# One program for sorting, experts and gated stage, with the first expert's w1 split inside the sorting stage

**Profile.** How to read it: one execution, slowest core, us unless ns; L and a number is a source line. 1 busy time by engine, 2 the same in 40 slices (tenths; PEclk the granted TensorE clock), 3 DMA queues, 4 the chain that set the end, 5 groups by cost and what they waited for, 6 DMA issues and landing times.

```text
span 1208.6 us, 20525 instructions
## 1 busy us (share of the span) xinstructions
PE 1163.4 (96%) x6960; PEld 999.7 (83%) x6960; DVE 462.9 (38%) x1006; ACT 496.7 (41%) x951; POOL 467.3 (39%) x544
## 2 busy tenths in 40 slices
PE   5999999999899799999999999999959999999998
PEld 4677677676697598989898998989859999898997
DVE  6777777777356421212121211212123131231211
ACT  4677676766551242334333333333342122231211
POOL 4766667664120244546464645555441000000000
PEclk9999999999999899999999999999979999999999
DMA  5332433421423534333333242324230201112000
GB/s 176 107 129 99 140 120 130 140 84 51 131 73 122 200 121 167 101 131 113 117 116 130 100 141 87 138 95 129 95 121 1 79 12 67 41 37 78 9 18 27
DMA packets 57234, 120.11 MB, mean 99 GB/s; under 512 B 10032, under 2 KB 18224, under 8 KB 57200
## 3 DMA queue, kind: packets, MB, share of 16 engines
q1 hardware_dynamic: 50400, 97.64, 23.7%
q0 software_dynamic: 6800, 22.03, 5.6%
HBM read 97.89 MB, written 21.76 MB: 99 GB/s over the span
## 4 chain that ended last, share of the span: by engine, by line
PE 64%; DVE 1%; DMA 1%; ACT 0%; issue 0%; SPq 0%; POOLq 0%; DVEq 0%; ACTq 0%
PE ps L1189 18%; PE ps L1201 18%; PE ps L1237 17%; PE ps L1251 8%; PE ps L1169 2%; PE ps L1212 1%; DMA k_w_raw<-y_scratch 0%; DVE e_w_lo L1368 0%; DMA y_scratch<-e_y_sb,e_dest 0%; DVE e_xT_lo L1362 0%; DVE k_w_raw L1389 0%; DVE e_xT_lo L1395 0%; SPq L1086 0%; ACT e_w_hi L1265 0%; ACT k_w_raw L1311 0%
## 5 line engine op out<-in xcount | busy, mean ns | idle before, releaser
L1120 POOL TENSOR_TENSOR e_w_lo<-k_w_raw,e_w_hi 128x512 fp32r<-128x512 f32 (+1 forms) x97 | 160.2, 1667 | 70.3 <-ACT e_w_hi L1265 69.4
L1189 PE MATMUL ps<-e_xT_hi,e_w_hi 128*128 128x312 f32 x512 | 157.8, 308 | 0.2 <-issue 0.2
L1189 PE MATMUL ps<-e_xT_lo,e_w_hi 128*128 128x312 f32 x512 | 157.4, 307 | 0.0
L1189 PE MATMUL ps<-e_xT_hi,e_w_lo 128*128 128x312 f32 x512 | 157.3, 307 | 0.0
L1377 DVE SCALAR_TENSOR_TENSOR e_hT_lo<-ps,e_hT_hi 128x312 fp32r<-128x312 f32 x128 | 61.8, 483 | 195.9 <-ACT e_hT_hi L1286 195.9
L504 DVE TENSOR_REDUCE neg_max<-ps 128x1 f32<-128x576 f32 x144 | 109.0, 757 | 63.6 <-PE ps L330 59.3
L1237 PE MATMUL ps<-e_xT_hi,e_w_hi 128*128 128x384 f32 x384 | 129.2, 337 | 1.6 <-DVE e_xT_lo L1395 1.6
L1237 PE MATMUL ps<-e_xT_hi,e_w_lo 128*128 128x384 f32 x384 | 129.0, 336 | 0.0
L1237 PE MATMUL ps<-e_xT_lo,e_w_hi 128*128 128x384 f32 x384 | 129.0, 336 | 0.0
L1201 PE MATMUL ps<-e_w_hi,e_hT_hi 128*128 128x512 f32 (+1 forms) x320 | 128.5, 402 | 0.0
L1201 PE MATMUL ps<-e_w_hi,e_hT_lo 128*128 128x512 f32 (+1 forms) x320 | 125.2, 391 | 0.0
(11 more groups left out here) (206 smaller groups left out, 2326.7 us busy)
## 6 DMA issues: line engine op xcount, KB each, us to landing
k_w_raw<-in_moe_w SPq DMA_DIRECT2D x18, 2048.0 KB, 8.4
a_q_raw<-in_q SPq DMA_DIRECT2D x15, 640.0 KB, 4.5
a_k_raw<-in_k SPq DMA_DIRECT2D x15, 576.0 KB, 5.6
k_w_raw<-y_scratch SPq DMA_DIRECT2D x10, 768.0 KB, 5.5
v_sb<-in_v SPq DMA_DIRECT2D x16, 352.0 KB, 2.8
k_raw<-x_scratch SPq DMA_DIRECT2D x18, 256.0 KB, 2.7
out<-e_x_rows SPq DMA_DIRECT2D x18, 256.0 KB, 2.0
x_scratch<-e_x_rows SPq DMA_DIRECT2D x16, 256.0 KB, 2.3
```

What stands on the lines that cost most here:

```text
L1120: nc.gpsimd.tensor_tensor(lo[:, c, :], raw[:, c, :], as_f32(hi[:, c, :]), ALU.subtract).then_inc(lo_sem, 1)
L1189: last = nc.tensor.matmul(ps[:, 2 * (f % 2) + half, 0:HALF], w[:, c, f * P:(f + 1) * P], x[:, c, cols], start=(c == 0 and r == 0), stop=(c ...
```

**Timings so far.**

| | us |
|---|---|
| median of 3 runs (lowest to highest) | 1210.99 (1210.58 to 1211.58) |
| profiled execution, its own time | 1210.36 |
| span of its trace | 1208.6 |
| PE busy | 1163.4 (96%) |
| DVE busy | 462.9 (38%) |
| ACT busy | 496.7 (41%) |
| POOL busy | 467.3 (39%) |
| mean granted TensorE clock | 0.985 |

**Reference program.**

```python
x = attention(q, k, v, tau)                        # 2304 x 512
noisy = x @ w_gate + log1p(exp(x @ w_noise)) * noise
top2, top2_w = two largest of noisy, softmax of the two
for e in range(8):
    out[mask] += top2_w * (relu(x[mask] @ w1[e]) @ w2[e])
a, b = out @ moe2_w1, out @ moe2_w2
return ((a * b) @ w3) @ w_out
```

**Patch.**

`routing` and `dense` no longer open a block of their own. Each returns five functions, one for each engine, and one block calls for every engine first that of `routing` and then that of `dense`, with no barrier between. All semaphores live as long as the whole kernel. `w1_hi` and `w1_lo` get memory of their own beside that of `routing`; the other buffers of `dense` lie over those of `routing` (`r_spare`, `r_val` and `r_tmp` and the held places of `wr` and `noise` are kept out of the overlay). ScalarE rounds the first w1 in `routing`, behind the sixth of its eight copies of w34; GpSimd subtracts the last quarter of it before it waits for the slot table; VectorE subtracts the other three quarters in one go behind the table, before it touches x. The rest of the diff is indentation and `m.sem` to `sems.sem`, left out here.

```diff
-def routing(nc, ps, ident, keep, x_dram, w34_dram, w1, w2):
+def routing(nc, ps, ident, keep, m, sems, x_dram, w34_dram, w1, w2):
...
-    with ExitStack() as ctx:
-        m = Mem(nc, ctx)
...
-        block = ctx.enter_context(nc.Block())
...
-        @block.gpsimd
-        def _(pool):
+    def gpsimd(pool):
...
+        pool.wait_ge(keep.w1_hi_done, DC)
+        nc.gpsimd.tensor_tensor(keep.w1_lo[:, DC - 1, :], keep.w1_raw[:, DC - 1, :], as_f32(keep.w1_hi[:, DC - 1, :]),
+                                ALU.subtract).then_inc(keep.w1_lo_done, 1)
         pool.wait_ge(slots_known, 1)
         nc.gpsimd.tensor_copy(keep.rows[:], keep.slot_token[:, 0:BLK]).then_inc(keep.rows_ready, 1)
...
-        @block.scalar
-        def _(act):
+    def scalar(act):
...
             for i in range(FC):
                 act.wait_ge(w34_done, i + 1)
...
                 nc.scalar.activation(w34_sb[i % WB], ps[:, 4 + i % 2, :], ACT.Copy).then_inc(w34_copied, 1)
+                if i == FC - 3:
+                    act.wait_ge(keep.w1_loaded, 16)
+                    for c in range(DC):
+                        nc.scalar.activation(keep.w1_hi[:, c, :], keep.w1_raw[:, c, :], ACT.Copy).then_inc(keep.w1_hi_done, 1)
...
+    return sync, gpsimd, tensor, scalar, vector
...
-def dense(nc, ps, ident, keep, x_dram, w1, w2, y_dram, w34_dram, out):
+def dense(nc, ps, ident, keep, m, sems, x_dram, w1, w2, y_dram, w34_dram, out):
...
-        w1_hi = m.sb("e_w1_hi", [P, DC, DFF], F32R)
-        w1_lo = m.sb("e_w1_lo", [P, DC, DFF], F32R)
+    w1_hi, w1_lo, w1_hi_done, w1_lo_done = keep.w1_hi, keep.w1_lo, keep.w1_hi_done, keep.w1_lo_done
...
-            low(0, DC - 1, w1_raw, w1_hi, w1_lo, w1_hi_done, w1_lo_done, DC)
...
             begin_at(act, y_copied, 1)
-            act.wait_ge(w1_loaded, 16)
             for b in range(BLK):
-                if b < DC:
-                    split_hi(0, b, w1_raw, w1_hi, w1_hi_done)
                 xT_high(0, b)
...
-            for b in range(BLK):
-                if b < DC - 1:
-                    dve.wait_ge(w1_hi_done, b + 1)
-                    nc.vector.tensor_tensor(w1_lo[:, b, :], w1_raw[:, b, :], as_f32(w1_hi[:, b, :]),
-                                            ALU.subtract).then_inc(w1_lo_first, 1)
-                xT_low(0, b)
+        for c in range(DC - 1):
+            dve.wait_ge(w1_hi_done, c + 1)
+            nc.vector.tensor_tensor(w1_lo[:, c, :], w1_raw[:, c, :], as_f32(w1_hi[:, c, :]),
+                                    ALU.subtract).then_inc(w1_lo_first, 1)
+        for b in range(BLK):
+            xT_low(0, b)
...
-                routing(nc, ps, ident, keep, x_dram, w34_dram, a["moe_w1"], a["moe_w2"])
-            dense(nc, ps, ident, keep, x_dram, a["moe_w1"], a["moe_w2"], y_dram, w34_dram, out)
+            keep.w1_hi, keep.w1_lo = (outer.enter_context(nc.sbuf_tensor(f"e_{x}", [P, DC, DFF], F32R))
+                                      for x in ("w1_hi", "w1_lo"))
...
+            with ExitStack() as early:
+                for held in (keep.wr, keep.noise):
+                    early.enter_context(nc.sbuf_tensor(f"held_{held.name}", list(held.shape), F32))
+                route = routing(nc, ps, ident, keep, Mem(nc, early), m, x_dram, w34_dram, a["moe_w1"], a["moe_w2"])
+            with ExitStack() as late:
+                apply = dense(nc, ps, ident, keep, Mem(nc, late), m, x_dram, a["moe_w1"], a["moe_w2"], y_dram, w34_dram, out)
+                block = late.enter_context(nc.Block())
...
+                @block.tensor
+                def _(pe):
+                    route[2](pe)
+                    apply[2](pe)
```

More of the change, by code:

```diff
@@ L962, in dense @@
-def dense(nc, ps, ident, keep, x_dram, w1, w2, y_dram, w34_dram, out):
+    x_in, x_loaded = keep.x_in, keep.x_loaded
+    xT = [keep.raw[1][:, i, :].rearrange("p (c t) -> p c t", c=DC) for i in range(2)]
+    logit = m.sb("r_logit", [P, TT, 2 * NE])
+    wr, noise_sb, w3_nat, wo_nat = keep.wr, keep.noise, keep.w3_nat, keep.w2_raw
+    w3T_hi = m.sb("r_w3T_hi", [P, FC, DFF], F32R)
+    w3T_lo = m.sb("r_w3T_lo", [P, FC, DFF], F32R)
+    wo_hi = m.sb("r_wo_hi", [P, FC, D], F32R)
+    wo_lo = m.sb("r_wo_lo", [P, FC, D], F32R)
@@ new lines, in routing @@
+    w34_sb = [keep.raw[1][:, 2 + i, :] for i in range(WB - XB)] + x_in
+    OH = 4
+    rev = m.sb("r_rev", [P, TT, NE])
+    rows_before = m.sb("r_rows_before", [P, P])
+    ones = m.sb("r_ones", [P, P])
+    iota_lo = m.sb("r_iota_lo", [P, P])
+    iota_u = m.sb("r_iota_u", [P, NU, NE])
+    dest1 = [m.sb(f"r_dest1_{i}", [P, TT]) for i in range(2)]
+    spare, val, tmp = keep.spare, keep.val, keep.tmp
+    work = [m.sb(f"r_work{i}", [P, TT, NE]) for i in range(6)]
+    small = [m.sb(f"r_small{i}", [P, TT]) for i in range(6)]
@@ new lines, in routing @@
+    hot = [m.sb(f"r_hot{i}", [P, TT, NE]) for i in range(2)]
+    both = m.sb("r_both", [P, TT, NE])
+    pad = 16
+    cum = [m.sb(f"r_cum{i}", [P, pad + TT, NE]) for i in range(2)]
+    ucum = [m.sb(f"r_ucum{i}", [P, 4 + NE]) for i in range(2)]
+    units = m.sb("r_units", [P, NE])
+    ubase = m.sb("r_ubase", [P, NE])
+    uwork = m.sb("r_uwork", [P, NU, NE])
+    urow = m.sb("r_urow", [P, NU])
+    slot_lo = [m.sb(f"r_slot_lo{i}", [P, TT]) for i in range(2)]
+    slot_blk = [m.sb(f"r_slot_blk{i}", [P, TT]) for i in range(2)]
@@ new lines, in routing @@
+    itmp = m.sb("r_itmp", [P, TT], I32)
+    slot_i = m.sb("r_slot_i", [P, TT], I32)
+    oh_lo = [m.sb(f"r_oh_lo{i}", [P, P]) for i in range(OH)]
+    oh_blk = [m.sb(f"r_oh_blk{i}", [P, LW]) for i in range(OH)]
+    pool_consts = sems.sem("r_pool_consts")
+    tri_step = sems.sem("r_tri_step")
+    w3T_done = sems.sem("r_w3T_done")
+    w3_hi = sems.sem("r_w3_hi")
+    w3_lo = sems.sem("r_w3_lo")
+    wo_hi_done = sems.sem("r_wo_hi_done")
+    wo_lo_done = sems.sem("r_wo_lo_done")
+    xT_done = sems.sem("r_xT_done")
@@ new lines, in routing @@
+    xT_copied = sems.sem("r_xT_copied")
+    logit_done = sems.sem("r_logit_done")
+    logit_copied = sems.sem("r_logit_copied")
+    step = sems.sem("r_step")
+    abs_done = sems.sem("r_abs_done")
+    exp_done = sems.sem("r_exp_done")
+    one_plus = sems.sem("r_one_plus")
+    ln_done = sems.sem("r_ln_done")
+    gap_done = sems.sem("r_gap_done")
+    gap_exp = sems.sem("r_gap_exp")
+    both_done = sems.sem("r_both_done")
+    rank_done = sems.sem("r_rank_done")
+    hot_done = sems.sem("r_hot_done")
@@ new lines, in routing, with sync @@
+    units_known = sems.sem("r_units_known")
+    slots_known = sems.sem("r_slots_known")
+    inv_done = sems.sem("r_inv_done")
+    w34_done = sems.sem("r_w34_done")
+    w34_copied = sems.sem("r_w34_copied")
+    w34_stored = keep.w34_stored
+    NT3 = 2 * FC
+    INV = 2 * TT
+    MID = 4 * FC + 6
+    def sync(sp):
+        for i in range(2):
+            sp.wait_ge(keep.x_stored[i], 48 * (NPAIR // 2))
+        for n in range(XB, TT):
+            sp.wait_ge(xT_done, n - XB + 1)
+            sp.dma_start(x_in[n % XB], x_t[n]).then_inc(x_loaded[n % XB], 16)
+        sp.wait_ge(units_known, 1)
+        for w_raw, w, sem in ((keep.w1_raw, w1, keep.w1_loaded), (keep.w2_raw, w2, keep.w2_loaded)):
+            e = sp.value_load(keep.unit_expert[0:1, 0:1], min_val=0, max_val=NE)
+            sp.dma_start(w_raw[:], w.rearrange("e (c p) n -> e p c n", p=P)[bass.ds(e, 1)].rearrange(
+                "a p c n -> p (a c) n")).then_inc(sem, 16)
+        for i in range(FC):
+            sp.wait_ge(w34_copied, i + 1)
+            sp.dma_start(w34_v[i], w34_sb[i % WB]).then_inc(w34_stored[i % WB], 16)
@@ new lines, in tensor, with transpose_w3, transpose_x, logits @@
+    def tensor(pe):
+        def transpose_w3(n):
+            jc, i0 = n // 2, 4 * (n % 2)
+            if n >= 2:
+                pe.wait_ge(w3_lo, n - 1)
+            for a in range(4):
+                last = nc.tensor.transpose(ps[:, 6 + n % 2, a * P:(a + 1) * P],
+                                           w3_nat[:, i0 + a, jc * P:(jc + 1) * P], ident[:])
+            last.then_inc(w3T_done, 1)
+        def transpose_x(n):
+            pe.wait_ge(x_loaded[n % XB], 16 * (n // XB) + 16)
+            if n >= 2:
+                pe.wait_ge(xT_copied, n - 1)
+            for c in range(DC):
+                last = nc.tensor.transpose(ps[:, n % 2, c * P:(c + 1) * P], x_in[n % XB][:, c * P:(c + 1) * P], ident[:])
+            last.then_inc(xT_done, 1)
+        def logits(n):
+            pe.wait_ge(xT_copied, n + 1)
+            if n >= 2:
+                pe.wait_ge(logit_copied, n - 1)
+            for c in range(DC):
+                last = nc.tensor.matmul(ps[:, 2 + n % 2, 0:LW], xT[n % 2][:, c, :], wr[:, c, :],
+                                        start=(c == 0), stop=(c == DC - 1))
+            last.then_inc(logit_done, 1)
+        for n in range(TT):
+            transpose_x(n)
+            if n < NT3:
+                transpose_w3(n)
+            if n >= 1:
+                logits(n - 1)
+        logits(TT - 1)
+        def product(i, jc):
```

(214 more changed lines are left out.)

1113 lines of the change are left out of this document (405 added, 708 removed).

**After the run.** New time over old: 0.9955, so close to no change.

The kernel after takes 1205.13 us (median of 5 runs, 1204.51 to 1206.56) against 1210.99 us (5 runs, 1209.73 to 1211.85): ratio 0.9955, 95% interval 0.9943 to 0.9967, so 5.9 us less. One sentence ahead was imprecise: `w1_hi` and `w1_lo` do get memory that nothing else of `routing` uses at that time, but it is the place from which w3 was read earlier.

What follows compares the result with a forecast made beforehand. TensorE, nearly gapless from the first up-projection, bounds the kernel. Fifth gather 408.18 + 3.7 us, transposes 1.09 and semaphores 0.2 put that start near 413.2 instead of 421.35, 8.1 us earlier: 1202.8 us, range 1199.8 to 1206.0.

Steps and rivals of the forecast that it cites:

- an earlier first up-projection comes off the time: From the first up-projection on, TensorE runs nearly without a gap, so its start 8.1 us earlier shortens the kernel.
- Afterwards neither barrier nor w1 stands there: Before the first up-projection, at 421.35 us before: the barrier and w1's subtractions (1.23 us for one) leave the path.
- ScalarE finds w1 at 393.3 us, the rounding and GpSimd's subtraction end by about 400 us, before the table: In routing: w1, asked for near 381 us, lands in 10.2 us; its early split ends before the slot table.
- the far case: GpSimd's early subtraction or a late w1 holds table and gathers up 10 us or more: about 1214 us; slower 0.03.
- VectorE's three subtractions fall under the gathers: End of routing: VectorE subtracts three quarters of w1 while the gathers run, off the path to the first up-projection.
- 1 to 2 us: Likelier smaller loss at the gathers: stores of w34 and VectorE's subtractions beside them slow them by 1 to 2 us.
- The fifth gather ends last, 3.7 us after its issue, its transposes add 1.09 us: Before the first up-projection: issue at 408.18 us, landing at 411.9, then transposes and 0.2 us of semaphores.
- the forecast 413.2 us: Forecast start of the first up-projection, 8.1 us earlier than the 421.35 us of the kernel before.
- The price of the low clock is unchanged: First up-projection: 1.2 GHz lasts over 4 us past the first product; sparse transposes keeping 2.4 GHz would save up to 2.
- Later units don't change, and give nothing back: Units after the first: TensorE sets their pace, so none of the 8.1 us gained is lost there.

**Why the prediction was nearly right, and what was mis-sized.**

The forecast was 1202.8 us with a range of 1199.8 to 1206.0; 1205.13 us was measured. The direction was right, and so was the mechanism, that an earlier first up-projection comes off the time; the gain was put at 8.1 us and came out at 5.9.

**The main cause of the gain is that the barrier is gone.** In the kernel before it ended at 413.46 us, about 0.5 us after the last gather had landed, and only then did the ladder begin in which VectorE alternates the subtractions of w1 and of x. With the barrier put back alone the kernel took 1211.17 us, ratio 1.0006 to before; with no barrier but the split of w1 in its old place it took 1205.50 us, and its first up-projection started as early as in the changed kernel (34.8 and 35.25 us after the first one-hot matmul of the slot table, 40.6 before). With the late split the ladder begins at 408.0 us instead of 413.5 and runs while the gathers land.

**"Afterwards neither barrier nor w1 stands there", both counted as gain:** half wrong. As it is built, the early split gains nothing of its own. Behind a barrier it saves 1.4 us, but it delays the issue of the last gather by 2.0 us and so the end of the barrier by 1.3, so that barrier and early split together give 40.5 us to the first product, as before. With no barrier and GpSimd's quarter moved behind the gathers, what is left of it is worth something: 1203.33 us, against 1205.50 with the late split.

**"ScalarE finds w1 at 393.3 us, the rounding and GpSimd's subtraction end by about 400 us, before the table":** right in time (393.12 us, ended at 399.46), but counted as free. GpSimd's 2.37 us of subtraction held one of VectorE's one-hot writes for 2.17 us instead of 0.28, and the table came 0.85 us later. Moved behind the gathers, it no longer did (21.29 us from first one-hot matmul to cast instead of 22.19). The prediction named this meeting only as the far case in which all would be lost, with 10 us or more; it costs 0.9 us: the long write takes 1.9 us more, and the time that VectorE otherwise spends waiting for TensorE absorbs about 1 us of that. By the Trainium skill, "SBUF — State Buffer", section "Who interferes with whom", VectorE in a mode that uses two ports, or with two inputs in SBUF, shares a pair of ports with GpSimd, which one instruction holds to its end while "the other fully blocks". The trace agrees: GpSimd's instruction ended at 399.46 us and the long write at 399.54; which mode the write was in, no run shows.

**"VectorE's three subtractions fall under the gathers":** they do, but stretched their issue. From cast to fifth issue it took 7.20 us instead of 6.10 (one issue 1.96 us instead of 0.95). Held back until the gathers were issued, they left it at 6.10. This is 1.1 us, part of the "1 to 2 us" of slower gathers that the prediction saw as likely and left out of its sum.

**"The fifth gather ends last, 3.7 us after its issue, its transposes add 1.09 us":** the fifth landed 4.5 us after its issue, and the fourth only 0.7 us before it, 5.06 us after its own, so that the transposes of both blocks stood behind that landing at 1.2 GHz, 1.97 us. From fifth issue to first product it was 5.86 us, where the prediction had 5.0. The 3.7 us were the median of five landings; in the kernel before, the fifth alone already took 4.7 us. With that number the sum would have been 414.2 us to the first product.

These three terms, 0.85 + 1.1 + 0.84 us, are the 2.8 us by which the up-projection missed the forecast 413.2 us.

**"The price of the low clock is unchanged":** about right between the two kernels (29.86 and 29.48 us for the first unit's up-projection), but the price isn't fixed: over the eight kernels it was 28.37 to 30.15 us, where one of the full-speed units takes 27.5, and the gated stage's first up-projection took 34.9 to 36.3 us against 33.3. The first range alone, 1.8 us, is about as wide as the runs of the changed kernel lie apart (1204.51 to 1206.56 us). It may be part of why the profiled executions differ by 3.8 us and the medians by 5.9, which is not shown, since only one execution of each kernel has its trace here.

**"Later units don't change, and give nothing back":** wrong by 0.9 us in the trace. A unit took 57.23 us instead of 57.10, with unchanged instructions, because three small tiles moved all buffers of the stage up by 960 bytes. The kernel before with that shift alone took 57.23 us a unit; the changed kernel with 64 bytes more took 57.09. The chunks of the gated stage, 0.04 us faster each with the same shift, give about 0.2 us of it back.

What was not tried: the transfer of w34, which now begins at 412.26 us and may lengthen the landings that it meets, and a kernel in which none of the collisions happens. Against the first speaks that with GpSimd's subtraction behind the gathers the transfer began at 410.62 us, 1.80 us after the fifth issue instead of 2.13, and the last two gathers landed sooner after their issue (4.6 and 4.0 us against 5.1 and 4.5).

**What to carry to other kernels.**

Before early work is added to fill idle engines at a stage boundary, take the barrier alone away and look: here it gave the whole gain, and the added overlap as first built cost as much as it brought; it paid only when one of its collisions was taken out. For a transfer that ends last, take the landing of that one transfer from the trace and not the median of its group. Work that is put into the idle time of GpSimd or VectorE is only free if the other of the two is not doing something on the path at that moment; look for the pair, not for the idle engine. And when a change moves buffers, compare the steady-state loop to two decimals: a shift of 960 bytes cost 0.14 us a unit.

**What the runs showed of the hardware.**

- A VectorE instruction was held until GpSimd's subtraction had ended: a one-hot write (128 columns) took 2.17 us instead of 0.28, a subtraction with both inputs in SBUF (1024 columns) 2.71 instead of 1.2. A VectorE subtraction of x, with one input in PSUM, took its usual 0.69 us beside the same GpSimd instruction (in the kernel before, VectorE's at 420.05 us, GpSimd's from 419.32 to 421.68 us).
- An indirect gather's issue on GpSimd took 1.96 us instead of 0.95 beside VectorE's `tensor_tensor` subtractions. The Trainium skill, "SBUF — State Buffer", "Who interferes with whom", infers from a probe that `tensor_tensor` doesn't hold descriptor writing up, while it does meet GpSimd's reads. Here the issue of a gather was held; which of the two it met, no run shows.
- The pace of a loop in which TensorE never waits depended on where its buffers lie: 57.09 us at 0 and 1024 bytes, 57.23 us at 960. In the gated stage a chunk took 51.38 us at 0 and 1024 bytes and 51.34 at 960. The reason is not known.
- A barrier between two blocks ended about 0.5 us after the last gather of GpSimd had landed, in three kernels (413.46, 413.53 and 414.45 us against 412.9, 413.0 and 413.9).
- After a stretch in which TensorE was mostly idle it stayed at 1.2 GHz for 1.5 us of the next stage in one kernel and 5.3 us in another, by the granted clock of the stretches (0.58 in 414 to 416 us; 0.50 to 420 us and 0.91 in 420 to 422), though their up-projections started within 1 us of each other (414.2 and 415.1 us).
